# Another order of the work on five engines, in the first attention unit and the first group of an attention and expert kernel

## The diff under test

No instruction is added or removed; the same ones stand in another order on their engines. The load of the fifth pair's queries and keys is issued ahead of the first expert's weights. On TensorE the second pair's transposes stand ahead of the fifth pair's scores. On ScalarE, VectorE and GpSimd the lists of the first unit are written out anew. In the first group the first of two exponentials stands ahead of the second Relu (`high`), the first inverse ahead of the second `low`, and the casts of the weights stand at the end of each pair of chunks; GpSimd makes the fourth mask between the casts of the weights.

```diff
--- before.py
+++ after.py
@@ -57,6 +57,10 @@
 
 ONE_EPS = 1.0 + 1e-6
 LOG_SHIFT = 63
+
+
+W1_HIGH_AT = ((4,), (5,), (6, 7), ())
+W2_HIGH_AT = ((0, 1), (2,), (3, 4), (5, 6, 7))
 
 
 X2_SLOT = 5
@@ -284,10 +288,9 @@
                 if pair:
                     load_v(0, pair - 1)
             load_v(0, PAIRS - 1)
+            load_qk(1, 0)
             for c in range(FC):
                 load_raw(0, c)
-                if c == 2:
-                    load_qk(1, 0)
             sp.dma_start(prob[:, :, :], probs).then_inc(prob_in, 16)
             sp.dma_start(a_sb[:, :], a.partition_broadcast(P)).then_inc(ab_in, 16)
             sp.dma_start(b_sb[:, :], b.partition_broadcast(P)).then_inc(ab_in, 16)
@@ -424,9 +427,9 @@
             pe.wait_ge(ident_made, 1)
             turn(0)
             values(0)
+            turn(1)
             pe.wait_ge(masked, 6)
             scores(4)
-            turn(1)
             values(1)
             turn(2)
             values(2)
@@ -514,44 +517,51 @@
                     .then_inc(x2_hi, 1)
 
             nc.scalar.preload_act_table_set("natural_log_exp_and_others")
-            exponentials(0)
-            exponentials(1)
-            for w in range(PAIRS - 1):
-                exponentials(2 * w + 2)
-                exponentials(2 * w + 3)
-                if w:
-                    attention_hi(w - 1)
-                take_turned(2 * w)
-                take_turned(2 * w + 1)
-                if w:
-                    high_w1(0, w - 1)
-            attention_hi(PAIRS - 2)
-            take_turned(HEADS - 2)
-            take_turned(HEADS - 1)
+            for u in range(4):
+                exponentials(u)
+            take_turned(0)
+            take_turned(1)
+            exponentials(4)
+            exponentials(5)
+            attention_hi(0)
+            take_turned(2)
+            take_turned(3)
+            exponentials(6)
+            exponentials(7)
+            attention_hi(1)
+            take_turned(4)
+            take_turned(5)
+            high_w1(0, 0)
+            take_turned(6)
+            take_turned(7)
+            attention_hi(2)
+            high_w1(0, 1)
+            attention_hi(3)
             exponentials(HEADS)
-            attention_hi(PAIRS - 1)
             exponentials(HEADS + 1)
+            high_w1(0, 2)
+            high_w1(0, 3)
             for k in range(UNITS - 1):
                 for f in range(0, FC, 2):
                     w = (k + 1) * PAIRS + f // 2
+                    more = w + 1 < UNITS * PAIRS
                     high(k, f)
-                    if k == 0 and f + 2 < FC:
-                        high_w1(0, f + 2)
                     take_turned(2 * w)
                     take_turned(2 * w + 1)
+                    if more:
+                        exponentials(2 * w + 2)
                     if not (k or f >= LAG):
                         high(k, f + 1)
-                    if w + 1 < UNITS * PAIRS:
-                        exponentials(2 * w + 2)
+                    if more:
                         exponentials(2 * w + 3)
-                    if k == 0 and f + 3 < FC:
-                        high_w1(0, f + 3)
                     attention_hi(w)
                     if k or f >= LAG:
                         high(k, f + 1)
                     if k == 0:
-                        high_w2(0, f)
-                        high_w2(0, f + 1)
+                        for c in W1_HIGH_AT[f // 2]:
+                            high_w1(0, c)
+                        for c in W2_HIGH_AT[f // 2]:
+                            high_w2(0, c)
             act.wait_ge(ab_in, 32)
             nc.scalar.activation(b1_abs[:, :], b_sb[:, 1:2], ACT.Abs).then_inc(b1_ready, 1)
             for k in range(UNITS - 1, START[MOE]):
@@ -710,14 +720,20 @@
                 mask(u)
                 maximum(u)
             dve.wait_ge(small_set, 1)
-            for w in range(PAIRS):
-                for u in (2 * w + 2, 2 * w + 3):
-                    mask(u)
-                    maximum(u)
-                    invert(u - 2)
-                if w:
-                    attention_lo(w - 1)
-            attention_lo(PAIRS - 1)
+            for u in range(2, 8):
+                mask(u)
+                maximum(u)
+                invert(u - 2)
+            attention_lo(0)
+            invert(6)
+            mask(8)
+            maximum(8)
+            invert(7)
+            attention_lo(1)
+            mask(9)
+            maximum(9)
+            attention_lo(2)
+            attention_lo(3)
             invert(HEADS)
             invert(HEADS + 1)
             for k in range(UNITS - 1):
@@ -730,10 +746,11 @@
                         maximum(2 * w + 2)
                         maximum(2 * w + 3)
                     low(k, f)
+                    if more:
+                        invert(2 * w + 2)
                     if not (k or f >= LAG):
                         low(k, f + 1)
                     if more:
-                        invert(2 * w + 2)
                         invert(2 * w + 3)
                     if k and f == LAG - 1:
                         take_sums(k - 1)
@@ -866,22 +883,35 @@
             make_mask(1)
             for u in range(HEADS):
                 normalise(u)
-                if u in (2, 3):
-                    make_mask(u)
-                if u == 5:
-                    low_w1(0, 0)
+                if u == 3:
+                    make_mask(2)
+            low_w1(0, 0)
             low_w1(0, 1)
             normalise(HEADS)
             normalise(HEADS + 1)
-            for c in range(0, FC, 2):
-                if c + 2 < FC:
-                    low_w1(0, c + 2)
-                normalise(HEADS + 2 + c)
-                if c + 3 < FC:
-                    low_w1(0, c + 3)
-                normalise(HEADS + 3 + c)
-                low_w2(0, c)
-                low_w2(0, c + 1)
+            low_w1(0, 2)
+            make_mask(3)
+            low_w1(0, 3)
+            normalise(HEADS + 2)
+            normalise(HEADS + 3)
+            low_w1(0, 4)
+            low_w2(0, 0)
+            low_w2(0, 1)
+            normalise(HEADS + 4)
+            normalise(HEADS + 5)
+            low_w1(0, 5)
+            low_w2(0, 2)
+            low_w1(0, 6)
+            normalise(HEADS + 6)
+            normalise(HEADS + 7)
+            low_w2(0, 3)
+            low_w1(0, 7)
+            low_w2(0, 4)
+            normalise(HEADS + 8)
+            normalise(HEADS + 9)
+            low_w2(0, 5)
+            low_w2(0, 6)
+            low_w2(0, 7)
             nc.gpsimd.memset(log_bias[:, :], ONE_EPS * 2.0 ** -LOG_SHIFT)
             nc.gpsimd.memset(exp_bias[:, :], -LOG_SHIFT * math.log(2.0))
             for u in range(2 * HEADS + 2, UNITS * HEADS):
```

## What the kernel has to compute

```python
# attention: batch 2, heads 8, seq 576, head_dim 64
scores = np.matmul(q, k.transpose(0, 1, 3, 2)) / np.sqrt(D)
scores = np.where(masks[None], scores, -1e9)
attn = np.exp(scores - scores.max(-1, keepdims=True))
attn = attn / (attn.sum(-1, keepdims=True) + 1e-09)
x = np.matmul(attn, v)                      # -> 1152 tokens x 512
# experts: 4 of w1 512x1024 and w2 1024x512
p = domain_probs / (domain_probs.sum(-1, keepdims=True) + 1e-09)
out = sum(p[:, e:e + 1] * (np.maximum(x @ w1[e], 0.0) @ w2[e]) for e in range(4))
# rational layer, 512x2048 and 2048x512
h = out @ w_in
g = (a[0] + a[1]*h + a[2]*h**2 + a[3]*h**3) / (1.0 + abs(b[0])*abs(h) + abs(b[1])*h**2 + 1e-6)
return g @ w_out
```

## The kernel as it stood

| | before |
|---|---|
| time, median of 3 (lowest to highest) | 673.01 us (672.8 to 673.87) |
| the profiled execution: its time, its span | 675.67 us, 673.9 us |
| mean granted TensorE clock | 0.982 |
| TensorE matmul busy | 654.2 us, 97% |
| VectorE busy | 308.3 us, 46% |
| ScalarE busy | 304.5 us, 45% |
| GpSimd busy | 216.6 us, 32% |
| chain that ended last | PE 93%, ACT 2%, DMA 2%, DVE 1%, issue 1% |

### One profiled run, no edit

One profiled execution on the slowest core, in us unless ns is written; L12 is line 12 of the kernel. 1 busy time (PEld: TensorE's weight loads), 2 busy tenths in 40 slices (PEclk: granted clock), 3 DMA queues, 4 the chain that ended last, 5 costly groups with the idle time before them and its releaser, 6 DMA issues.

```text
span 673.9 us, 9784 instructions
## 1 busy us (share of the span) xinstructions
PE 654.2 (97%) x3716; PEld 586.6 (87%) x3716; DVE 308.3 (46%) x600; ACT 304.5 (45%) x756; POOL 216.6 (32%) x217
## 2 busy tenths in 40 slices
PE   5789999999999999999999999999999999999997
PEld 4678888999999999999999999999999999999996
DVE  6445555221212121212121212125988888889896
ACT  5677565222221122211122211225778787877774
POOL 4467222133320033320033310034642466642221
PEclk8589999999999999999999999999999999999999
DMA  9526410000430000330001420001220000001011
GB/s 317 210 94 211 141 48 1 1 1 12 127 113 0 1 1 28 127 96 1 0 1 31 126 94 1 0 1 62 97 93 1 0 2 1 0 1 48 0 48 48
DMA packets 13079, 36.83 MB, mean 55 GB/s; under 512 B 1832, under 2 KB 2856, under 8 KB 13032
## 3 DMA queue, kind: packets, MB, share of 16 engines
q1 hardware_dynamic: 13032, 36.20, 15.9%
HBM read 33.84 MB, written 2.36 MB: 54 GB/s over the span
## 4 chain that ended last, share of the span: by engine, by line
PE 93%; ACT 2%; DMA 2%; DVE 1%; issue 1%; POOL 0%; POOLq 0%; DVEq 0%; ACTq 0%
PE ps_h L376 45%; PE ps_o L393 43%; DMA scratch<-in_qk_plain 2%; PE ps_a L326 2%; ACT scratch L472 1%; PE ps_o L353 1%; PE ps_a L338 1%; PE ps_q L338 1%; PE ps_b L353 0%; DVE scratch L635 0%; PE ps_a L414 0%; DVE acc L698 0%; PE ps_h L338 0%; POOL scratch L830 0%; ACT w_hi L501 0%
## 5 line engine op out<-in xcount | busy, mean ns | idle before, releaser
L376 PE MATMUL ps_h<-x_hi,w_hi 128*128 128x384 f32 (+1 forms) x608 | 202.9, 334 | 0.0
L376 PE MATMUL ps_h<-x_hi,w_lo 128*128 128x384 f32 (+1 forms) x608 | 200.8, 330 | 0.0
L376 PE MATMUL ps_h<-x_lo,w_hi 128*128 128x384 f32 (+1 forms) x608 | 200.1, 329 | 0.0
L495 ACT ACTIVATE h_hi<-ps_h 128x384 fp32r<-128x384 f32 (+1 forms) x104 | 48.6, 467 | 289.7 <-PE ps_h L376 289.6
L683 DVE SCALAR_TENSOR_TENSOR h_lo<-ps_h,h_hi 128x384 fp32r<-128x384 f32 (+1 forms) x104 | 54.7, 526 | 272.3 <-ACT h_hi L495 272.3
L393 PE MATMUL ps_o<-w_hi,h_lo 128*128 128x512 f32 x432 | 170.8, 395 | 0.0
L393 PE MATMUL ps_o<-w_lo,h_hi 128*128 128x512 f32 x432 | 170.5, 395 | 0.0
L393 PE MATMUL ps_o<-w_hi,h_hi 128*128 128x512 f32 x432 | 169.3, 392 | 0.4 <-POOL h_lo L857 0.3
L846 POOL TENSOR_TENSOR w_lo<-raw,w_hi 128x512 fp32r<-128x512 f32 x48 | 61.9, 1290 | 216.2 <-ACT w_hi L501 215.5
L376 PEld LDWEIGHTS ps_h<-x_hi,w_hi 128*128 128x128 f32 x608 | 115.6, 190 | 7.4 <-issue 0.3
L376 PEld LDWEIGHTS ps_h<-x_lo,w_hi 128*128 128x128 f32 x608 | 115.6, 190 | 5.6
(11 more groups left out here) (80 smaller groups left out, 574.2 us busy)
## 6 DMA issues: line engine op xcount, KB each, us to landing
raw<-in_weights SPq DMA_DIRECT2D x48, 512.0 KB, 3.5
scratch<-in_qk_dil SPq DMA_DIRECT2D x8, 352.0 KB, 4.8
scratch<-in_qk_plain SPq DMA_DIRECT2D x8, 304.0 KB, 6.2
out_t<-acc SPq DMA_DIRECT2D x9, 256.0 KB, 2.2
scratch<-in_v_dil SPq DMA_DIRECT2D x8, 208.0 KB
scratch<-in_v_plain SPq DMA_DIRECT2D x8, 192.0 KB, 4.8
prob<-in_probs SPq DMA_DIRECT2D x1, 18.0 KB, 12.6
a_sb<-in_a SPq DMA_DIRECT2D x1, 2.0 KB, 11.2
```

Source lines behind the costliest of these rows:

```text
L376: last = nc.tensor.matmul(h_of(k, f), w[:, f, dc, :], x, start=dc == 0 and i == 0, stop=dc == DC - 1 and i == 2)
L495: nc.scalar.activation(h_hi[:, s % RING, 0:ITER[k][2]], h_of(k, f), ACT.Relu).then_inc(hi_moe, 1)
```

## Measured

Run time went down by 0.64%.

The changed kernel took 669.06 us (median of 4, 668.73 to 669.29) against 673.31 us before (median of 4, 672.8 to 673.87): 4.25 us less, ratio 0.9936 with a 95% interval of 0.9919 to 0.9954. Forecast were 666.2 us, 664.2 to 669.2: the direction is right, the time lies 0.14 us inside the upper edge of the range, the gain is 4.3 us where 6.8 were forecast.

A forecast was written before the change was run, and what follows sets the result against it. TensorE is busy without a gap from about 50 us, so only the opening counts. Gains 5.2 + 1.7 + 1.2 + 1.2 = 9.3 us, less waits of 0.7, 0.3, 0.8 and up to 1 us, leave 6.8: 673.0 - 6.8 = 666.2 us (664.2 to 669.2).

The forecast's parts named there:

- The first unit: Opening of the kernel: the first inner product was to start near 24.7 us instead of 29.9, about 5.2 us gained.
- the 1.95 us wait for ScalarE's copy of the third pair: TensorE's wait on ScalarE in the opening: most of its 1.95 us was to go, within the 5.2 us.
- The load: Opening: TensorE's 2.41 us wait for the fifth pair's queries and keys was to go, within the 5.2 us.
- The masks of the first group: First group: masks about 1.7 us earlier, taking nearly all of a 1.94 us wait and all of a 1.16 us wait.
- The inner product at half speed: Slow stretch of TensorE at 41.4 us: was to run at full speed, 2.63 to 1.44 us, 1.2 us gained.
- The new waits for weights: Losses of 0.7, 0.3 and 0.8 us: seventh inner chunk's low part, with normalisations and fourth outer chunk queued behind.
- The late cast: Cast that ScalarE now takes late; the low part of the seventh inner chunk was to wait for it.
- The premise of a GpSimd with hardly any time left: GpSimd was already 9.25 us busy of 10 where the last weights are prepared; this stood against the gains.
- wait of 0.3 us for the normalisations: New TensorE wait of 0.3 us, as the normalisations queue behind the seventh inner chunk's low part.
- slow start: A slow start of TensorE, counted against the gains at up to 1 us beyond the new waits.
- the clock term: Slow stretch of TensorE at 41.4 us going from half to full speed, 2.63 to 1.44 us: 1.2 us gained.

## Review

### Why the prediction was right in direction and too large in size

**The main cause.** The change makes the kernel 4.25 us faster (673.31 to 669.06 us) because TensorE, which alone sets the end from 60 us on, gets through the opening that much sooner. With the first unit's new lists alone the kernel took 669.95 us, 3.5 us under the kernel before; with the first group's alone 672.64 us, 0.9 us under it. Within the first unit VectorE's order is the part that is needed: putting only that back cost 3.0 us (672.05 us) and moved the first inner product, the first expert matmuls, from 25.8 to 28.8 us. In VectorE's old order the masks of heads 6 and 7 stand behind a residual that is not ready (VectorE idles 2.95 us for it), and through the inverses and GpSimd's normalisations they hold TensorE's transposes. Whether that order would be enough by itself, without the other new lists, was not tried.

**The first unit, said to bring 5.2 us.** It brought 3.6 us at the first inner product (29.33 to 25.78 us, with an execution of the kernel before at its median). The prediction let most of the 1.95 us wait for ScalarE's copy of the third pair go. That step failed: the wait is 2.44 us in the changed kernel. ScalarE, busy 5.00 us of the 5 from 15 to 20 us, comes to that copy only at 19.45 us. What did go were the waits for GpSimd behind it (0.95 and 0.60 us in that execution of the kernel before) and the one for the load ahead of it. Carrying the lists through by hand to 24.7 us came out 1.1 us early; how the 1.1 us divide over the steps is not known. Another 0.5 us was in the profile that I read, where that product started at 29.85 us.

**The load, said to remove a 2.41 us wait.** The wait went, but with the load alone put back the kernel took 669.22 us, the same; with TensorE's order around it alone put back, 669.2 us. ScalarE sets the pace there: the third pair's value products, which wait for its copy, start at 20.20 us in the changed kernel, 19.71 with the load put back and 19.68 with TensorE's order put back. Both put back together was not run, so each move may only make the other one needless: in the kernel before, ScalarE idled 1.49 us for the transposes behind that load. The 2.41 us were not a term of their own, yet they stood first among the reasons for the 5.2 us.

**The masks of the first group, said to bring 1.7 and 1.2 us.** Right: the waits fell from 1.94 and 1.16 us to 0.31 us and none, and TensorE's lead grew from 3.6 us at the first inner product to 6.3 us at the seventh pair's transposes. With the exponentials put back behind the second Relu, 1.42 and 0.64 us of waits returned and the kernel took 671.15 us, 2.1 us more.

**The inner product at half speed, said to bring 1.2 us.** This term was not there. It rested on one execution, which took 675.67 us where the median is 673.3. In another, of 673.4 us, the same product takes 1.47 us and not 2.63, after the same 1.94 us wait; the granted clock is 1.00 over 40 to 45 us. The wait does not force the half speed: it followed in one of these two executions and not in the other.

**The new waits for weights, said to be 0.7, 0.3 and 0.8 us.** Measured were 1.06 and 0.64 us, 1.7 us where 1.8 was forecast. The late cast was named and was the cause of both: GpSimd idled 4.52 us for it, made the seventh inner chunk's low part at 47.37 us, and came to the fourth outer chunk's at 50.27 us, behind it and two normalisations; with the casts moved up both waits went (668.0 us). The premise of a GpSimd with hardly any time left (9.25 us busy of 10) did not hold ahead of the late cast, and no wait of 0.3 us for the normalisations was seen. The prediction missed a 1.20 us wait for masks at 29.0 us: the first inner product took 2.0 us (25.78 to 27.80) where it had taken 2.86, and TensorE arrived before the masks. It costs little: with the load put back that product took 2.86 us, the wait was gone, and the time was the same.

**The sum.** 9.3 us of gains less 1.8 and less up to 1 us of slow start gave 6.8 us. The misses are the clock term (1.2 us) and the first unit (5.2 - 3.6 = 1.6 us): 6.8 - 1.2 - 1.6 = 4.0 us, against 4.25 measured. That it closes so well is partly luck: the 1.20 us wait for masks that was not foreseen stood against 0.86 us by which the first inner product was shorter. And it was the width of the range, not the sum, that held the measured time, 0.14 us inside its upper edge.

### What to carry to other kernels

Before a term is read from a profiled execution, hold that execution's own time against the median: what lies above the median is not there to be won, and half-speed stretches are the first suspects. On a chain through five in-order engines the longest wait need not be the one worth taking away; ask of each engine's list what stands ahead of the piece that is ready. Where two moves each take the same wait away, putting back one alone says nothing of the pair. When one wait is gone, look again: with the late casts moved up, 1.6 us still lay behind them, in four instructions that do almost no work.

### What the runs showed of the hardware

A VectorE instruction of 9 columns can take as long as GpSimd's neighbour. The addition over `prob_sum` took 0.82 us in the kernel before, 1.35 us in the changed one, 2.08 us with the casts moved up, and 0.17 us where GpSimd was idle. Each of the long ones ended within 0.05 us of an instruction of GpSimd: at 62.62 and 62.59 us, 55.64 and 55.61 us, 54.44 and 54.40 us. The last two of them ran over the border between two GpSimd instructions that followed each other without a gap, and ended with the second. The changed kernel, VectorE and then GpSimd:

```profile
54.09 0.16 DVE L679 TENSOR_REDUCE prob_sum<-prob 128x9 f32<-128x36 f32 x1
54.29 1.35 DVE L681 TENSOR_SCALAR prob_sum<-prob_sum 128x9 f32<-128x9 f32 x1
```

```profile
53.99 1.62 POOL L847 TENSOR_TENSOR scratch<-scratch 96x384 f32<-96x384 f32 x2
```

The product of `prob` and `prob_sum` took 0.20 us, and 1.23 us beside GpSimd; the reduction took 0.16 to 0.18 us always, also in the rows above, beside GpSimd. The Trainium skill, on its page SBUF — State Buffer, in the section Who interferes with whom, says that VectorE and GpSimd share one pair of ports under an exclusive lock, that `tensor_scalar` in a two-port mode and instructions with two SBUF inputs contend for it, and that `tensor_reduce` does not. The durations agree in all three; in which mode the addition ran, no trace shows.

TensorE's clock in the opening differs between executions of one kernel: after the same 1.94 us wait the granted clock of the kernel before was 0.67 over 42 to 45 us in one execution and 1.00 over 40 to 45 us in another. And the granted clock of a row has to be held against the durations beside it. In the kernel with the first unit alone the clock reads 1.00 from 10 to 30 us, and yet its work there is at half speed: sixteen value matmuls take 1.23 us, as they do in the changed kernel at a clock of 0.50, and 0.72 us at full speed. Its window of 20 to 25 us (busy of PE, PEld, DVE, ACT and POOL, then the clock, the DMA share and GB/s) and its TensorE timeline, then the changed kernel's timeline at full speed:

```profile
20.00:25.00 5.00, 4.22 (x46) 3.70 (x48) 1.82 (x4) 3.14 (x8) 2.79 (x3) 1.00 0.96 330
```

```profile
20.28 1.23 PE L356 MATMUL ps_b<-scratch 104*64 104x72 f32 x16 [1.39 <-ACT scratch L485]
```

```profile
43.18 0.72 PE L356 MATMUL ps_b<-scratch 104*64 104x72 f32 x16
```

The twelve matmuls of its first inner product start 0.21 us apart, which is the pace of the half-speed 2.86 us. Why the clock's record misses this is not known.

Where TensorE waits for the others anyway, half speed costs nothing. The third pair's transposes took 1.20 us with the load put back and 0.71 us with TensorE's order put back; the wait for ScalarE behind them was 0.78 and 2.44 us, and the value products started at 19.71 and 19.68 us. The length of such a wait says how early TensorE came, not what the wait costs.
